# Expert logits taken out of the attention's values product, and the mask written in place

**Trace summary.** One profiled execution on the slowest core, in us unless ns is written; L12 is line 12 of the kernel. 1 busy time (PEld: TensorE's weight loads), 2 busy tenths in 40 slices (PEclk: granted clock), 3 DMA queues, 4 the chain that ended last, 5 costly groups with the idle time before them and its releaser, 6 DMA issues.

```text
span 1157.1 us, 19451 instructions
## 1 busy us (share of the span) xinstructions
PE 1107.7 (96%) x6835; PEld 1020.6 (88%) x6836; DVE 550.1 (48%) x919; ACT 506.8 (44%) x897; POOL 214.1 (19%) x187
## 2 busy tenths in 40 slices
PE   4999999999999889999999989999999999999995
PEld 4999999999999768888888879999999899999994
DVE  5777777666657656366345246322322223223221
ACT  4777777768766635355335343221221211212211
POOL 2533444442421012212211110010010100100101
PEclk9999999999989989999999999999999999999998
DMA  4222332332101336366455133010010010100000
GB/s 165 98 76 85 135 104 79 113 138 68 56 1 63 113 111 243 129 208 234 138 190 191 38 102 112 26 55 1 1 55 1 22 35 1 55 1 1 28 1 28
DMA packets 34276, 95.47 MB, mean 83 GB/s; under 512 B 2888, under 2 KB 5192, under 8 KB 34192
## 3 DMA queue, kind: packets, MB, share of 16 engines
q1 hardware_dynamic: 28112, 73.05, 18.4%
q0 software_dynamic: 5904, 21.26, 5.4%
q10 hardware_dynamic: 176, 0.02, 0.0%
HBM read 79.36 MB, written 14.95 MB: 82 GB/s over the span
## 4 chain that ended last, share of the span: by engine, by line
PE 63%; DVE 1%; issue 1%; DMA 1%; POOL 0%; ACT 0%; DVEq 0%; POOLq 0%
PE hb L1105 13%; PE hp L1055 10%; PE yp L1082 10%; PE hp L1119 9%; PE gp L1105 7%; PE vp L1105 7%; PE xb L1119 4%; PE hb L1067 2%; PE xb L1040 1%; PE yp L1090 1%; DMA x_in<-x_rows,token_of 1%; POOL out L1027 0%; DVE r_row_b L1417 0%; DVE xt_lo L1336 0%; PE gp L1147 0%
## 5 line engine op out<-in xcount | busy, mean ns | idle before, releaser
L358 PE MATMUL o_ps<-v_in,prob_t 128*128 128x66 f32 (+1 forms) x1440 | 180.2, 273 | 0.0
L358 PEld LDWEIGHTS o_ps<-v_in,prob_t 128*128 128x128 f32 x1440 | 174.6, 194 | 0.0
L536 DVE TENSOR_REDUCE neg_max<-scores 128x1 f32<-128x576 f32 x144 | 108.9, 756 | 104.0 <-PE scores L321 103.7
L414 ACT ACTIVATE prob_t<-scores 128x640 f32<-128x640 f32 (+3 forms) x163 | 112.8, 692 | 92.0 <-PE scores L331 87.0
L548 DVE SCALAR_TENSOR_TENSOR prob<-scores,thresh,expo 128x576 f32<-128x576 f32 x144 | 116.5, 809 | 3.4 <-ACT expo L407 3.4
L331 PE MATMUL scores<-ident,prob 128*128 128x128 f32 x720 | 105.0, 277 | 6.7 <-DVE prob L548 6.7
L321 PE MATMUL scores<-kt_hi,qt 128*128 128x288 f32 x320 | 104.1, 341 | 6.1 <-DVE kt_lo L608 3.0
L407 ACT ACTIVATE expo<-scores,neg_max 128x576 f32<-128x576 f32 x144 | 107.1, 744 | 6.0 <-DVE neg_max L536 6.0
L1105 PE MATMUL hb<-f_xt_hi,w_hi 128*128 128x384 f32 x288 | 97.4, 338 | 0.0
L1105 PE MATMUL hb<-f_xt_hi,w_lo 128*128 128x384 f32 x288 | 96.6, 335 | 0.0
L1105 PE MATMUL hb<-f_xt_lo,w_hi 128*128 128x384 f32 x288 | 96.5, 335 | 0.0
(11 more groups left out here) (239 smaller groups left out, 2434.4 us busy)
## 6 DMA issues: line engine op xcount, KB each, us to landing
stage<-in_moe_w SPq DMA_DIRECT2D x18, 1024.0 KB, 5.3
stage_more<-in_moe_w SPq DMA_DIRECT2D x14, 1024.0 KB
q_raw<-in_q SPq DMA_DIRECT2D x16, 640.0 KB, 5.2
k_raw<-in_k SPq DMA_DIRECT2D x16, 576.0 KB, 3.8
ys<-y_out POOLq DMA_DIRECT2D x21, 256.5 KB, 3.1
v_in<-in_v SPq DMA_DIRECT2D x16, 330.0 KB, 2.9
stage<-in_moe_w_val SPq DMA_DIRECT2D x3, 1024.0 KB, 5.4
rows<-ys POOLq DMA_DIRECT2D x3, 769.5 KB, 4.6
```

The lines of the kernel that those rows point to most:

```text
L358: last = nc.tensor.matmul(dst, prob_t[:, u % 3, 128 * c:128 * (c + 1)], src, start=(c == 0), stop=(c == KEY_CHUNKS - 1))
L414: nc.scalar.activation(prob_t[:, u % 3, 0:cols], scores[u % 3][:].rearrange("p a c -> p (a c)")[:, 0:cols], ACT.Copy).then_inc(s_pt_sb, 1)
L536: V.tensor_reduce(neg_max[:, t:t + 1], scores[u % 3][:, :, 0:HALF], mybir.AxisListType.XY, ALU.max, negate=True).then_inc(s_max, 1)
```

**Old kernel.**

- median of 3 runs: 1158.74 us (1156.34 to 1159.52)
- profiled execution, its own time: 1158.84 us
- its span: 1157.1 us
- attention stage: 0 to about 393 us
- TensorE busy over the span: 1107.7 us, 96%
- VectorE, ScalarE, GpSimd: 550.1, 506.8, 214.1 us
- mean granted TensorE clock: 0.988

**Computes.**

```python
scores = q @ k.T / 8                       # 32 heads, 576 x 576
thresh = max(scores, -1) - tau
attn = softmax(where(scores >= thresh, scores, -1e9))
x = attn @ v                               # joined over heads: (2304, 512)
xn = x / (norm(x) + 1e-6)
en = expert_emb / (norm(expert_emb) + 1e-6)        # (8, 512)
logits = xn @ en.T / moe_tau
expert_idx = argmax(logits, 1)             # then gate weight and two-layer expert
```

**Change tried.** The logit units go, and with them the list of units. Instead the values product carries the logits. For a head h and the keys' values V the share of the logits is attn @ (V @ en_h.T), so own_values computes V @ en_h.T for the next pair: five fp32 matmuls whose stationary operand is V transposed (vt_in, a new input of 128x640 a pair, loaded by SP) and whose moving one is emb_2, 16 columns, eight for each batch of the pair with zeros across. It is issued behind the values product of step 3 (VE_AT) into free columns of the same bank; for pair 0 behind the second scores of the stage. own_out, on ScalarE, copies it beside V in v_in. The values product has 74 and 148 columns, and o_sb is as much wider. GpSimd multiplies the eight columns with the reciprocal sums and adds them to the logits in front of each normalise; in the last pair VectorE does. The embeddings are loaded twice side by side. Apart from this, the mask is written over the exponents (expo) instead of into prob.

```diff
-V_COLS = D + 2
+V_COLS = D + 2 + EXPERTS
+OWN = slice(D + 2, D + 2 + EXPERTS)
+VE_AT = 3
...
-def logit_units():
-    units = [(((t, t + 1), range(KC)), 79 + 4 * t) for t in range(TILES)]
-    units += [(((TILES + 2 * n, TILES + 2 * n + 2), range(0, 2)), 116 + 4 * n) for n in range(4)]
-    units += [(((2 * TILES - 1, 2 * TILES), range(0, 3)), 133)]
-    units += [(((TILES + a, TILES + a + 4), range(2, 3)), 137 + a) for a in (0, 4)]
-    units += [(((TILES + a, TILES + b), range(3, 4)), None) for a, b in ((0, 4), (5, 9), (4, 5))]
-    return units
...
-        prob = sb("prob", [128, 3, SEQ])
+        vt_in = sb("vt_in", [128, 2, KEY_CHUNKS * 128])
...
-        emb_sb = nc.alloc_sbuf_tensor_at("emb_sb", [EXPERTS, FEAT], F32, offset=weights.start)
-        emb_t = sb("emb_t", [128, KC, EXPERTS])
-        part = sb("part", [128, 3, TILES, EXPERTS])
+        emb_sb = nc.alloc_sbuf_tensor_at("emb_sb", [EXPERTS, HEADS, 2, D], F32, offset=weights.start)
+        emb_2 = sb("emb_2", [128, HEADS, 2 * EXPERTS])
+        own = sb("own", [128, TILES, EXPERTS])
+        share = sb("share", [128, TILES, EXPERTS])
...
+        def own_ps(p):
+            g = TILES * (p - 1) + VE_AT
+            return o_ps[g % 2][:, 2 * V_COLS:2 * V_COLS + KEY_CHUNKS * 2 * EXPERTS].rearrange("p (c n) -> p c n", c=KEY_CHUNKS)
...
-                    sp.wait_ge(s_o, behind(TILES * (p - 2) - 1))
+                    sp.wait_ge(s_o, TILES * (p - 2))
                 sp.dma_start(v_in[:, p % 3, :, :, :], v[p].rearrange("p (c s d) -> p c s d", c=KEY_CHUNKS, s=2)
                              ).then_inc(s_v[p % 3], 16)
+                if p >= 2:
+                    sp.wait_ge(s_o, max(TILES * (p - 3) + VE_AT + 1, 1))
+                sp.dma_start(vt_in[:, p % 2, :], vt[p]).then_inc(s_vt[p % 2], 16)
...
-            def tokens_t(u, n):
-                (first, end), chunks = LOGIT_UNITS[n][0]
-                pe.wait_ge(s_pt_sb, u - 2)
-                pe.wait_ge(s_x, HEADS if first < TILES else HEADS + 2 * chunks[-1] + 1 + (chunks[-1] < KC - 1))
-                if first >= TILES and chunks[-1] == KC - 1:
-                    pe.wait_ge(s_o_sb, behind(LAST + (8 if first == TILES + 4 else end - TILES - 1 - (first > TILES))))
-                dst = scores[u % 3][:].rearrange("p a c -> p (a c)")
-                for b, (t, c) in enumerate((t, c) for t in range(first, end) for c in chunks):
-                    last = nc.tensor.transpose(dst[:, 128 * b:128 * (b + 1)], x_sb[:, t, 128 * c:128 * (c + 1)], ident[:])
-                last.then_inc(s_pt, 1)
-            def values(u, g):
+            def own_values(p):
+                pe.wait_ge(s_vt[p % 2], 16 * (p // 2 + 1))
+                for c in range(KEY_CHUNKS):
+                    last = nc.tensor.matmul(own_ps(p)[:, c, :], vt_in[:, p % 2, 128 * c:128 * (c + 1)],
+                                            emb_2[:, p % HEADS, :], start=True, stop=True)
+                return last
...
+                    pe.wait_ge(s_own, p + 1)
...
+                if t == VE_AT and p + 1 < PAIRS:
+                    last = own_values(p + 1)
...
-            for c in range(KC):
-                last = nc.tensor.transpose(o_ps[1][:, EXPERTS * c:EXPERTS * (c + 1)], emb_sb[:, 128 * c:128 * (c + 1)],
-                                           ident[0:EXPERTS, 0:EXPERTS])
+            for n in range(HEADS):
+                last = nc.tensor.transpose(o_ps[1][:, EXPERTS * n:EXPERTS * (n + 1)],
+                                           emb_sb[:, n, :, :].rearrange("e s d -> e (s d)"), ident[0:EXPERTS, 0:EXPERTS])
             last.then_inc(s_et, 1)
-            for u in range(-2, len(UNITS) + 2):
-                if u >= 2:
-                    what, g = UNITS[u - 2]
-                    if u == 3:
-                        pe.wait_ge(s_emb_t, 1)
-                    if what == STEP:
-                        values(u - 2, g)
-                    else:
-                        logits(u - 2, g)
-                if u + 2 < len(UNITS):
-                    what, g = UNITS[u + 2]
-                    if what == STEP:
-                        scores_tile(u + 2, g)
-                if 0 <= u < len(UNITS):
-                    what, g = UNITS[u]
-                    if what == STEP:
-                        probs_t(u, g)
-                    else:
-                        tokens_t(u, g)
+            for g in range(-2, STEPS + 2):
+                if g >= 2:
+                    values(g - 2)
+                if g + 2 < STEPS:
+                    scores_tile(g + 2)
+                if g == -1:
+                    pe.wait_ge(s_emb_2, 2)
+                    own_values(0).then_inc(s_et, 1)
+                if 0 <= g < STEPS:
+                    probs_t(g)
...
-                    act.wait_ge(s_prob, g - 2)
-                nc.scalar.activation(expo[:, g % 3, :].rearrange("p (a c) -> p a c", a=2), scores[u % 3][:, :, 0:HALF],
+                    act.wait_ge(s_pt, g - 2)
...
+            def own_out(p):
+                act.wait_ge(s_v[p % 3], v_ready(p))
+                nc.scalar.activation(v_in[:, p % 3, :, :, OWN],
+                                     own_ps(p).rearrange("p c (s e) -> p c s e", s=2), ACT.Copy).then_inc(s_own, 1)
+            def values_out(g):
                 p, t = g // TILES, g % TILES
-                act.wait_ge(s_o, u + 1)
+                act.wait_ge(s_o, g + 1)
                 if p >= 2 and t == 0:
                     act.wait_ge(s_x, p - 1)
+                if t == VE_AT and p + 1 < PAIRS:
+                    own_out(p + 1)
...
-                act.wait_ge(s_last_inv, 2 * t + 2)
+                act.wait_ge(s_last_inv, 3 * t + 3)
...
-            act.dma_start(emb_sb[:], emb).then_inc(s_emb, 16)
+            for side in range(2):
+                act.dma_start(emb_sb[:, :, side, :], emb.rearrange("e (h d) -> e h d", h=HEADS)).then_inc(s_emb, 16)
...
+            exp_tile(0)
+            act.wait_ge(s_et, 2)
+            own_out(0)
+            exp_tile(1)
...
-                if g >= 3:
-                    dve.wait_ge(s_pt, behind(g - 3))
-                V.scalar_tensor_tensor(prob[:, g % 3, :].rearrange("p (a c) -> p a c", a=2), scores[u % 3][:, :, 0:HALF],
-                                       thresh[:, t:t + 1], expo[:, g % 3, :].rearrange("p (a c) -> p a c", a=2),
+                probs = expo[:, g % 3, :].rearrange("p (a c) -> p a c", a=2)
+                V.scalar_tensor_tensor(probs, scores[g % 3][:, :, 0:HALF], thresh[:, t:t + 1], probs,
...
+                dve.wait_ge(s_last_inv, 3 * t + 2)
+                for rows, src in parts:
+                    last = V.tensor_scalar(own[rows, row_tile(t), :], src[rows, OWN], row_inv[rows, 1, t:t + 1], None, ALU.mult)
+                last.then_inc(s_last_inv, 1)
...
+            V.memset(emb_2[:], 0.0).then_inc(s_zero, 1)
...
-            V.tensor_scalar(emb_sb[:], emb_sb[:], es[:, 2:3], es[:, 3:4], ALU.mult, ALU.mult).then_inc(s_es, 1)
+            V.tensor_scalar(emb_sb[:].rearrange("e h s d -> e (h s d)"), emb_sb[:].rearrange("e h s d -> e (h s d)"),
+                            es[:, 2:3], es[:, 3:4], ALU.mult, ALU.mult).then_inc(s_es, 1)
...
-            dve.wait_ge(s_o_sb, UNIT_OF[LOGITS, HEADS_4_5] + 1)
-            rest = TILES - 1
-            V.tensor_tensor(part[:, 0, 0:rest, :], part[:, 0, 0:rest, :], part[:, 1, 0:rest, :], ALU.add).then_inc(s_part, 1)
-            dve.wait_ge(s_part, 1)
-            dve.wait_ge(s_o_sb, len(UNITS))
-            V.tensor_tensor(logit[:, TILES:2 * TILES, :], part[:, 0, :, :], part[:, 2, :, :], ALU.add)
+                if g - 2 >= LAST:
+                    last_sum_inv(g - 2)
+            dve.wait_ge(s_logit, logit_parts(PAIRS - 2))
+            dve.wait_ge(s_last_inv, 3 * TILES)
+            V.tensor_tensor(logit[:, TILES:2 * TILES, :], logit[:, TILES:2 * TILES, :], own[:], ALU.add)
...
+                inv = row_inv[:, p % 2, :].rearrange("p (t a) -> p t a", a=1)
+                total = logit[:, tile0:tile0 + TILES, :]
+                first = p % HEADS == 0
+                if p >= 1:
+                    pool.wait_ge(s_logit, logit_parts(p - 1))
+                nc.gpsimd.tensor_tensor(total if first else share[:], o_sb[:, p % 2, :, OWN],
+                                        inv.broadcast_to([128, TILES, EXPERTS]), ALU.mult).then_inc(s_logit, 1)
+                if not first:
+                    pool.wait_ge(s_logit, logit_parts(p) - 1)
+                    nc.gpsimd.tensor_tensor(total, total, share[:], ALU.add).then_inc(s_logit, 1)
+                pool.wait_ge(s_logit, logit_parts(p))
+                inv = inv.broadcast_to([128, TILES, D])
```

More of the change, by code:

```diff
@@ L151, in pair_of_chunk, with attention @@
     return 5 + 2 * c
-def attention(nc, q, k, v, tau, emb, moe_tau, w1, w2, x_rows, weights, ident, consts, logit, squares, s_xrows):
+def attention(nc, q, k, v, vt, tau, emb, moe_tau, w1, w2, x_rows, weights, ident, consts, logit, squares, s_xrows):
     x_sb = weights.x
@@ L228, in attention @@
```

(7 more changed lines are left out.)

197 lines of the change are left out of this document (77 added, 120 removed).

**Predicted.** TensorE was taken to bound the attention stage. Terms of -35.3 (units), +12.9 (own_values), +1.8 (148 columns), +1.8 (start), +0.3 (last pair) and +0.1 (routing start) gave -18.4: 1158.8 to 1140.4 us, range 1134.4 to 1150.

**After the run.** New time over old: 0.9857, so faster.

The changed kernel took 1142.13 us (median of 4 runs, 1139.76 to 1146.3), against 1159.13 for the kernel before on the same chip (4 runs, 1156.34 to 1162.22). The ratio is 0.9857, with a 95% interval of 0.9816 to 0.9897: faster, by 1.4%. (A ratio here is taken over all the runs, so it is not exactly the quotient of the two medians.) The forecast was 1140.4, with a range of 1134 to 1150. The medians are 17.0 apart, where the sum said 18.4. The profiled execution after took 1139.76, the lowest of its four, and its span is 1138.2; before it was 1157.1. That is 18.9 less. The sum came out nearly right, but not all of its terms did, as the profile shows at once.

A forecast was written before the change was run, and what follows sets the result against it.

The forecast's parts named there:

- What bounds the kernel: Attention stage: TensorE, busy 59.76 of 60 us, sets the pace; what it no longer does is won unless a wait replaces it.
- The 19 units, -35.3: Attention stage: removing 19 pieces of logit work from TensorE's steps saves 35.3 us, about a third of it waiting.
- own_values, +0.86 a pair: TensorE, one step a pair: five new products take 1.12 us, partly hidden, adding 0.86; 12.9 us over 15 pairs.
- the cover of 0.26: Step beginning at 70.85: scores wait 0.26 us for ScalarE longer than TensorE needs, hiding that much of own_values.
- own_values like a unit: Rival, chance 0.08: the longer step breaks the rhythm, so a pair pays 1.85 us, not 0.86; 14.9 more, 1155.3.
- 148 columns, +0.11 a step: Each ninth step's values product, widened from 132 columns: 11 ns more for each of ten, 1.8 us over 16 steps.
- columns set the pace: Rival, chance 0.06: eight extra columns cost 0.9 ns each in all passes of the other 128 steps; 9.3 more, 1149.7.
- The start, +1.8: Before the first pairs: longer embedding scaling 0.53, second load 0.4 and own_values(0) 0.85 add 1.8 us, range 0.5 to 3.5.
- second load, 0 to 0.9 late, I take 0.4: At the start: a second 16 KB embeddings load precedes VectorE's scaling and delays it by 0.4 us.
- GpSimd holds VectorE: Rival, chance 0.06: in each pair GpSimd's kt_lo blocks VectorE's row sums and TensorE waits; 1158, or 1205 if the clock falls.
- The rest moved rigidly, 0: Everything after the routing starts: nothing there is changed, so it only shifts in time, at 0 us.
- The cover of everything else: Other new work on ScalarE, VectorE, GpSimd and SP, including own_out and the mask in place, is hidden and costs nothing.

**Why the prediction was right, and where it was not.**

**What bounds the kernel**: TensorE in each step. Right: in 60 to 340 us of the changed kernel it waits for almost nothing, and the stage behind the first milestone moved by -20.8 between the two profiles (-20.6 to -22.7 over all of them) where the sum said -20.2.

**The 19 units, -35.3**: not measured alone. With own_values and the columns at their measured prices, 15 x 0.82 + 16 x 0.14 = 14.5, and 0.4 for the end, the stage's -20.8 leaves -35.7 for the units; by the other profiles it is -35.5 to -37.6.

**own_values, +0.86 a pair**: measured 0.82. All three parts of the working were shown: the load pace of 0.112 (the second copy costs 1.12), the cover of 0.26 (one product in it is free; in the fifth step it costs 0.32 more), and no broken rhythm (no idle time behind it). "own_values like a unit" is out: a pair takes 21.82 and not 22.7.

**148 columns, +0.11 a step**: measured 14 ns a product pair, 0.14 a step; "columns set the pace" is out, 74 columns have 66's duration.

**The start, +1.8**: the step that failed. Two of its three parts held: the longer scaling was taken as 0.53 and came to 0.26 (11.94 to 12.66, against 9.20 to 9.66), own_values(0) was taken as 0.85 and cost 1.05. The term "second load, 0 to 0.9 late, I take 0.4" measured 2.7 (9.83 against 7.10), and with what it set off the first scores came 3.9 to 7.0 late; the whole start came to 6.4 in the profile, of which some 1.4 is the change of pace that came later in this execution (at 30.9 us, at 22.8 in before's). I had priced the load by its bytes, 16 KB more. Its form was not in that price: 64 consecutive elements a piece, thus 128 pieces of 256 B where there had been 8 rows of 2 KB. The double issue took ScalarE's queue 2.02 us in place of 0.59. The Trainium skill, "DMA: Bandwidth & Descriptors" (Specifications), wants at least 512 B a piece for full rate; no run here changed the size of the pieces alone, so which of count and size did it stays open. And I had taken the work behind it as moved, without asking what it is moved into: GpSimd's split, which begins when a transfer lands and not when VectorE is ready. It is the rival "GpSimd holds VectorE", which I expected in the pairs and which came true at the start.

**The rest moved rigidly, 0**: failed too, by -4.4, and nearly made the start good (+4.6 more than forecast). That the sum came within 0.5 us of the profile is therefore luck; the stage itself was forecast well. The routing's clock depends on where TensorE's waits fall, and the rest differs by 5.7 between two profiles of one and the same kernel. Which share of the 4.4 is the change's own isn't settled: three of four profiles of before lie 2 to 5 us above all those of changed kernels, one doesn't.

**The cover of everything else** held: the mask in place is nothing, GpSimd's two instructions (0.31 each) met nobody, and the granted clock was 1.00 up to the end of the stage.

**What to carry to other kernels.**

Price a transfer by its pieces as well as its bytes, and look up in the order of time whether its consumer is ahead of the first work of the bounding engine. Before an instruction of VectorE is moved later, look at what GpSimd does at the new time. One profile doesn't price the start of a kernel: with the same start code the first milestone stood anywhere from 26.3 to 32.7 us. Two edits seemed to bring it 2 to 3 us forward, and the medians of four runs each stayed where they were.

**What the runs showed of the hardware that was not expected.**

The first products ran at half pace while the granted clock read 1.00, and the change of pace came anywhere from 19 to 35 us; with TensorE kept busy from 1.8 us on it came at about 5 to 8, within the idle products. The clock can fall with TensorE busy all the time: twenty fp32 passes of 16 columns in a row were followed by 0.50 for 6.8 us in six pairs of thirteen and for 3.4 in a seventh; ten of them, in the changed kernel's 15 pairs, never were. A subtraction of VectorE's of 1.36 us took 3.95 beside one of GpSimd's, which itself grew from 2.93 to 4.03; their ends alternated, each one's work done after the other's end.
